# Layer 1 of a routed kernel: planning two slots' rows in the first slot, and writing nine slots out

## The edit

In slot 0 `plan_rows` moves from behind the slot's result to directly behind `plan_slots`, and ScalarE waits for the plan and the pads in slot 0, behind the squares of slot 1, where it then issues the load of slot 2's rows. The root of slot 1 moves from slot 0 to behind slot 1's Relu. The first nine slots are written out instead of seven, and in all of them the rows of slot i + 2 are asked for at the end of slot i. In slot 1 the transposes of slot 2 move from the middle of the product to before its last part, and their copy stands ahead of the gate.

```diff
--- before.py
+++ after.py
@@ -67,6 +67,7 @@
 Y_ROWS = (SLOTS + AHEAD) * P
 LATE = 2, 4, 6
 LATE_LOADS = 5, 7, 9
+WRITTEN = 9
 
 
 G = C
@@ -1289,7 +1290,7 @@
         keep["first"][n] for n in FIRST + FIRST_PAIRS + FIRST_PLAIN)
     SCALE, GATE = 9, 13
 
-    def loop(eng, body, written=LATE[-1] + 1):
+    def loop(eng, body, written=WRITTEN):
 
         for i in range(written):
             body(i, i % 2, i // 2)
@@ -1304,7 +1305,7 @@
 
         return eng.snap((used // 2) * 2)
 
-    def loop_nested(eng, body, written=LATE[-1] + 1):
+    def loop_nested(eng, body, written=WRITTEN):
 
         for i in range(written):
             body(i, i % 2, i // 2)
@@ -1388,21 +1389,20 @@
             act.wait_ge(s_xfree[q], turn + CREDIT)
             act.dma_start(x_in[:, q, :], io["sorted_rows"][bass.ds(row, P), :]).then_inc(s_xin[q], 16)
 
-        def norm(i, q, turn):
+        def sum_squares(i, q, turn):
 
             act.wait_ge(s_xin[q], 16 * (turn + 1) + CREDIT)
             if not is_slot(i, 0):
                 act.wait_ge(s_gate, GATE * (i - 1) + CREDIT)
             act.wait_ge(s_ssq, i + CREDIT)
             act.activation(square[:, :], x_in[:, q, 0:HD], ACT.Square, accum_out=col[:, q, 15:16]).then_inc(s_ssq, 1)
+
+        def root(i, q):
             act.wait_ge(s_ssq, i + 1 + CREDIT)
             act.activation(col[:, q, 0:1], col[:, q, 15:16], ACT.Sqrt).then_inc(s_root, 1)
 
         def body(i, q, turn):
-            if is_slot(i, 1):
-                act.wait_ge(s_plan, SLOT_STEPS + ROW_STEPS)
-                act.wait_ge(s_pads, 16 * E)
-            if not is_slot(i, 0) and late(i) is None:
+            if not isinstance(i, int):
                 load_x(i + 1, 1 - q, turn if q == 0 else turn + 1)
             half = KF // 2
             for g in range(0 if is_slot(i, 0) else 2):
@@ -1412,19 +1412,27 @@
                 hid = hid_t if late(i) is None else hid_d[:, late(i), :, :]
                 act.activation(hid[:, half * g:half * (g + 1), :], p_h[g][:, :, :], ACT.Relu).then_inc(s_relu, 1)
 
+            if is_slot(i, 1):
+                root(1, 1)
             act.wait_ge(s_arg, i + 1 + CREDIT)
             act.wait_ge(s_exp, i + CREDIT)
             act.activation(ex[:, :], lg[:, q, :], ACT.Exp, bias=col[:, q, 9:10],
                            accum_out=col[:, q, 10:11]).then_inc(s_exp, 1)
-            norm(i + 1, 1 - q, turn if q == 0 else turn + 1)
-            if isinstance(i, int) and late(i + 1) is not None:
+            sum_squares(i + 1, 1 - q, turn if q == 0 else turn + 1)
+            if is_slot(i, 0):
+                act.wait_ge(s_plan, SLOT_STEPS + ROW_STEPS)
+                act.wait_ge(s_pads, 16 * E)
+            else:
+                root(i + 1, 1 - q)
+            if isinstance(i, int) and i < WRITTEN - 1:
                 load_x(i + 2, q, turn + 1)
             act.wait_ge(s_y, i + 1 + CREDIT)
             if late(i) is not None:
                 act.sem_inc(s_out[q], 16)
                 return
             act.dma_start(io["y_rows"][bass.ds(place(i, shifted) * P, P), :], y_row[:, q, :]).then_inc(s_out[q], 16)
-        norm(0, 0, 0)
+        sum_squares(0, 0, 0)
+        root(0, 0)
         act.wait_ge(keep["s_redo"], REDO)
         shifted = act.value_load(shift[0:1, 0:1], min_val=0, max_val=AHEAD)
         rows_stored(act, keep["s_sc"])
@@ -1491,10 +1499,12 @@
             scale(i, q)
             if is_slot(i, 0):
                 plan_slots(dve, keep, s_plan)
-            if late(i) is not None:
+                plan_rows(dve, keep, s_plan)
+            turned_first = is_slot(i, 1) or late(i) is not None
+            if turned_first:
                 x_evac(i + 1, 1 - q)
             gate(i, q)
-            if not is_slot(i, 0) and late(i) is None:
+            if not (is_slot(i, 0) or turned_first):
                 x_evac(i + 1, 1 - q)
             dve.wait_ge(s_o, i + 1 + CREDIT)
             logits_out(i, q)
@@ -1503,8 +1513,6 @@
                 return
             dve.wait_ge(s_out[q], 16 * turn + CREDIT)
             dve.tensor_scalar(y_row[:, q, :], p_o[:, 0:HD], col[:, q, 12:13], None, ALU.mult).then_inc(s_y, 1)
-            if is_slot(i, 0):
-                plan_rows(dve, keep, s_plan)
 
         dve.wait_ge(keep["s_redo"], REDO)
         shifted = dve.value_load(shift[0:1, 0:1], min_val=0, max_val=AHEAD)
@@ -1547,7 +1555,7 @@
             for m in range(KF):
                 if m % (KF // 2) == 0:
                     pe.wait_ge(s_relu, 2 * i + m // (KF // 2) + 1 + CREDIT)
-                if m == 4 and not first:
+                if m == (KF - 1 if is_slot(i, 1) else KF // 2) and not first:
                     x_transposes(i + 1, 1 - q, turn if q == 0 else turn + 1)
                 if late(i) is None:
                     ins = pe.matmul(p_o[:, :], hid_t[:, m, :],
```

## The computation

```python
# attention, for each step t
cur = einsum('bhd,bhe->bhde', u * k[t], v[t])
y[t] = einsum('bhd,bhde->bhe', r[t], state + cur)
state = w[t][..., None] * state + einsum('bhd,bhe->bhde', k[t], v[t])

# layer 1: x is (3072, 384), w1 (8, 384, 1024), w2 (8, 1024, 384)
xn = x / (norm(x) + 1e-6); en = emb / (norm(emb) + 1e-6)
logits = xn @ en.T / tau
expert = argmax(logits, axis=1)
probs = softmax(logits); gate = probs[token, expert]
out[token] = gate * (relu(x[token] @ w1[expert]) @ w2[expert])

# layer 2: logits = x @ w_gate, pairs (token, expert) taken in falling order,
# each expert up to 384 tokens; out[token] = relu(x @ w1b[e]) @ w2b[e]
```

## The kernel as it stood

| what | value |
|---|---|
| median of 3 runs | 791.71 us (791.42 to 795.25) |
| the profiled execution's own time | 792.33 us |
| its span | 790.6 us |
| PE busy | 766.0 us (97%) |
| PEld busy | 563.0 us (71%) |
| DVE busy | 431.7 us (55%) |
| ACT busy | 323.6 us (41%) |
| POOL busy | 144.4 us (18%) |
| chain of waits that ended last | PE 53%, issue 14%, DMA 6%, DVE 4%, POOL 2% |
| p_h L1541 and p_o L1553 in that chain | 17% and 15% |

### One profiled run, no edit

The page is one execution under the profiler, slowest core; times in us unless marked ns, Lnnn a source line. Parts: engine busy times, 40 slices in busy tenths (PEclk is TensorE's granted clock), DMA queues, the critical chain, the costliest instruction groups (busy, mean ns, idle before and its releaser), DMA issues.

```text
span 790.6 us, 17026 instructions
## 1 busy us (share of the span) xinstructions
PE 766.0 (97%) x6016; PEld 563.0 (71%) x6017; DVE 431.7 (55%) x1161; ACT 323.6 (41%) x818; POOL 144.4 (18%) x152
## 2 busy tenths in 40 slices
PE   8999999996999999999999988999999999999997
PEld 7778888785888887778877765856656565665654
DVE  8999999844332333323333258575768677673000
ACT  5879797844444434444344420112121211112120
POOL 5131444340000000000000000112223130403201
PEclk9999999999999999999999999999999999999999
DMA  8989999636689775757665513341505052437100
GB/s 284 330 269 385 312 384 330 226 135 254 243 296 323 245 254 190 268 196 231 213 238 185 195 33 110 112 170 51 200 21 200 28 199 84 141 140 250 41 21 32
DMA packets 71977, 154.45 MB, mean 195 GB/s; under 512 B 5016, under 2 KB 40224, under 8 KB 71904
## 3 DMA queue, kind: packets, MB, share of 16 engines
q1 hardware_dynamic: 57072, 118.75, 42.4%
q0 software_dynamic: 6912, 23.75, 8.8%
q10 hardware_dynamic: 7920, 10.99, 4.2%
HBM read 134.78 MB, written 18.69 MB: 194 GB/s over the span
## 4 chain that ended last, share of the span: by engine, by line
PE 53%; issue 14%; DMA 6%; DVE 4%; POOL 2%; ACTq 0%; ACT 0%; POOLq 0%; DVEq 0%
PE p_h L1541 17%; PE p_o L1553 15%; PE p_gh L2047 7%; PE p_go L2077 7%; DMA out<-o_row,table 4%; POOL g_in L1735 2%; PE p_turn L1519 1%; PE p_search L2000 1%; DVE reach L1835 1%; DMA g_in<-y_rows,table 1%; PE p_gh L2061 1%; PE p_go L2090 1%; DMA sorted_rows<-rows,pos 1%; PE p_o L1557 1%; POOL out L1745 1%
## 5 line engine op out<-in xcount | busy, mean ns | idle before, releaser
L1541 PEld LDWEIGHTS p_h<-x_t,w1s 128*128 128x128 f32 x1248 | 144.6, 194 | 7.6 <-issue 1.2
L1541 PE MATMUL p_h<-x_t,w1s 128*128 128x128 f32 x1248 | 145.2, 277 | 1.1 <-issue 1.1
L1553 PE MATMUL p_o<-w2s,hid_t 128*128 (+1 forms) x384 | 134.3, 493 | 2.7 <-ACT hid_t L1413 2.7
L2077 PE MATMUL p_go<-w2s,g_hid 128*128 128x384 f32 x384 | 131.4, 489 | 0.0
L2047 PE MATMUL p_gh<-g_t,w1s 128*128 128x384 f32 x366 | 126.4, 494 | 0.0
L2077 PEld LDWEIGHTS p_go<-w2s,g_hid 128*128 128x128 f32 x384 | 70.4, 190 | 42.4
L1553 PEld LDWEIGHTS p_o<-w2s,hid_t 128*128 128x128 f32 x384 | 69.3, 190 | 43.2 <-issue 2.9
L2047 PEld LDWEIGHTS p_gh<-g_t,w1s 128*128 128x128 f32 x366 | 66.7, 190 | 43.8 <-issue 6.1
L1413 ACT ACTIVATE hid_t<-p_h 128x512 f32<-128x512 f32 x46 | 27.4, 597 | 127.8 <-PE p_h L1541 120.1
L1786 ACT ACTIVATE g_hid<-p_gh 128x384 f32<-128x384 f32 x64 | 31.4, 490 | 110.3 <-PE p_gh L2047 106.4
L1735 POOL DMA_INDIRECT g_in<-y_rows,table x24 | 29.2, 1217 | 247.5 <-DVE table L1906 142.8
(11 more groups left out here) (281 smaller groups left out, 1060.5 us busy)
## 6 DMA issues: line engine op xcount, KB each, us to landing
w1s<-in_w SPq DMA_DIRECT2D x28, 1536.0 KB, 6.4
kr_t<-in_kr_t SPq DMA_DIRECT2D x24, 512.0 KB, 6.0
w2t<-in_w_t SPq DMA_DIRECT2D x16, 768.0 KB
w1s<-in_w1b SPq DMA_DIRECT2D x8, 1536.0 KB, 6.5
w2s<-in_w2b SPq DMA_DIRECT2D x8, 1536.0 KB, 9.9
w2s<-in_w POOLq DMA_DIRECT2D x12, 768.0 KB, 6.5
w_pad<-in_w_t SPq DMA_DIRECT2D x24, 256.0 KB, 8.7
v_pad<-in_v_pad SPq DMA_DIRECT2D x24, 256.0 KB, 9.4
```

Of the source, the lines that this page charges most:

```text
L1541: ins = pe.matmul(p_h[g][:, m, :], w1s[:, q, a, f:f + P], x_t[:, q, a, :], start=(a == 0), stop=(a == KD - 1))
L1553: ins = pe.matmul(p_o[:, :], hid_t[:, m, :], w2s[:, bass.ds(half, 1), m, :].rearrange("p o n -> p (o n)"), start=(m == 0), stop=(m == KF - 1))
L2077: ins = pe.matmul(p_o[n % 2][:, :], hid[:, m, i * P:(i + 1) * P], w2s[:, p % 2, m, 0:HD], start=(m == 0), stop=(m == KF - 1))
```

## Measured

The edit saved 1.0% of the run time.

| | before | after |
|---|---|---|
| median of 6 runs | 791.84 us | 785.68 us (784.01 to 786.82) |
| ratio to before, 95% interval | | 0.9899 (0.9875 to 0.9922) |
| span of the profiled execution | 790.6 us | 783.2 us |
| layer 1, slot 1's first product to the last product's end | 285.49 us | 278.42 us |
| from there to the end | 325.23 us | 324.81 us |

The medians differ by 6.2 us, the spans by 7.4, and by the ratio 791.84 us would become 783.8. Part of the spread comes from other stages: the start of slot 1's first product alone moved from 179.9 to 182.2 us between two kernels that are the same up to there, with a granted clock of 1.00 in the first 60 us of the one and 0.94 in those of the other. The length of layer 1 in the trace leaves these stages out, and the gain is read from it: it lost 285.49 - 278.42 = 7.07 us. Each such length is that of one execution.

The account below looks back on a forecast made before the run. TensorE, busy 97% of the span, was taken as the bound, so only its pauses could be won. 4.4 - 1.0 + 1.5 = 4.9 us took 791.7 to 786.8 us, range 784.0 to 790.5.

Parts of the forecast that it names:

- Slot 1: the request at about 184.2, the rows on the way for 7.4 us again, 4.4 us won: Slot 1: request at about 184.2 once the buffer frees, rows land at 191.6, slot 2 starts about 192.9 instead of 197.28.
- About 1 us is given back in slot 2, whose late product is too short to hide slot 3's rows: Slot 2: slot 3's rows asked for at about 193.6, only two microseconds sooner, not four; about 1 us lost.
- The later requests hardly move, since they follow the same roots on ScalarE: Later written-out slots: asking for rows at the slot's end hardly changes request times; no term in the sum.
- Behind slot 8 the loop's pause stays and the clock holds: 1.5 us won: Loop entry moved behind slot 8's full product: 1.13 us pause stays, slot 7's 7.07 us product no longer slowed; 1.5 us won.
- Nothing behind layer 1 takes it back: After layer 1: no gain is lost, as weights are asked for by TensorE's progress.

## Afterwards

### Why the prediction was right in direction and too small

The forecast was 4.9 us won, 791.7 to 786.8 us, in a range of 784.0 to 790.5. Measured were 791.84 to 785.68 us; by the ratio of 0.9899 (0.9875 to 0.9922) the time is 783.8, just under that range, and in the traces layer 1 became 7.07 us shorter. **The main cause is the early plan in slot 0: the request for slot 2's rows, and slot 1's Relu behind it, go out sooner.** TensorE's wait for that Relu fell from 2.72 to 1.26 us and its wait of 3.29 us for the rows went away; together these are the 4.74 us by which slot 2 started sooner. With the change's parts in slots 0 and 1 alone, layer 1 was 5.27 us shorter than before. With the plan early, but slot 2's transposes put back into the middle of the product, or slot 1's root put back into slot 0, slot 2 still started 4.72 and 5.20 us sooner. With everything in place but the row plan put back behind slot 0's result, 3.19 of the 7.07 us were lost again, 1.9 us by TensorE's longer wait for the Relu and 1.4 us by a lower clock behind that wait, which does not follow every such wait (last section). The rest came from later slots, and that is where the sum was wrong.

- *Slot 1: the request at about 184.2, the rows on the way for 7.4 us again, 4.4 us won.* The size was nearly right (4.74 us by slot 2's start), in part by luck, since two errors cancel. The request went out at 185.05, since it had to wait for the last store of zeros, which landed at 184.25, and not only for the free buffer. The rows were faster: 5.8 us instead of 7.3. And they were no longer what slot 2 waited for: in the four kernels with the plan early and the transposes late, slot 2 started 5.87 to 5.88 us behind the start of slot 1's second product, whether the rows took 4.7 or 5.8 us, so that it hung on the Relu. In the five kernels in which this request precedes the 1.5 MB load of slot 3's weights (issued at 185.6 to 185.8) the rows took 4.7 to 5.8 us; in the three in which it follows that load, 6.2, 7.3 and 7.3 us. The Trainium skill says in "DMA: Bandwidth & Descriptors", section "Issuing engines are not separate DMA queues", that transfers started by different engines run on the same 16 DMA engines and interleave; by that rule, rows asked for behind the weights share with them for longer, and these landings agree.
- *About 1 us is given back in slot 2, whose late product is too short to hide slot 3's rows.* The request did come at 193.58, as forecast, but its rows took only 2.9 us and TensorE did not wait at the transposes of 198.91; 0.11 us was given back.
- *The later requests hardly move, since they follow the same roots on ScalarE.* This step failed. The request does not wait for the root: slot 4's rows were asked for at 201.96 us, and the root's activation ran at 202.38. In the program before, the request stood at the head of the next slot, behind the wait for VectorE's copy of the gate, and the row number was read only then. After the change slot 4's request came 1.05 us sooner against slot 3's first product, and slot 6's 0.98 us sooner against slot 5's. For slot 6 this paid: TensorE's wait for its rows, 0.82, 1.42 and 1.45 us in the three kernels with the request at its old place, is in none of the five with the new one, and slot 6 won 1.02 us. For slot 4 it did not: its rows took 5.5 to 5.7 us in those three kernels and 6.4 to 6.9 us in the five, which ate what the sooner request gave. TensorE's wait for them was 0.17 to 0.36 us in the three and between none and 0.51 us in the five, so that the 0.35 us won there in the kernel after lie within the scatter.
- *Behind slot 8 the loop's pause stays and the clock holds: 1.5 us won.* The clock held (slot 7's first product 5.60 instead of 7.07 us), but the pause went too: slot 7 started 1.06 us sooner, and nothing was seen at slot 9. In the three kernels with seven slots written out TensorE paused 1.12 to 1.13 us ahead of slot 7, behind a short product; in the five with nine it paused at neither place by more than 0.07 us. The Trainium skill has in "Advanced Engine Details and Errata", section "Sequencer Loop", a sequencer that pushes engine instructions into a queue and goes on reading; a loop's entry hidden behind a full queued product agrees with that, though no run here shows the queue itself. The faster product paid nothing: a new wait of 1.25 us for slot 8's rows came behind it, and slot 7 took 12.51 us before and 12.47 after. So slots 7 and 8 together brought 1.10 us, from the pause that the forecast had kept.
- *What writing out nine slots is worth.* Alone it gave 0.17 us in layer 1 and no change in time (ratio 0.9997, 0.9975 to 1.0018). Slot 7 started 0.49 us sooner and not 1.06, since slot 6's rows happened to take longer, and slot 8's rows then came 1.61 us late: slot 7 took 12.83 us. With the sooner requests it was worth 1.37 us: that much the kernel after lost with seven written out, where the slow product came with the pause. The forecast had put a price on each and none on their meeting.
- *The transposes' place and the root's.* Put back one at a time, each left layer 1 within 0.25 us of the kernel after. The root's place shows no price. The transposes in mid-product cost 0.42 us, which a sooner Relu hid in that run. They cover more when the rows are late: with the plan late, TensorE did not wait for the rows in slot 1 either, and slot 2 still started 1.45 us sooner than before the change, in spite of the lower clock. So the early plan or the late transposes will each hide the rows, but for 0.44 us at most, and only the early plan shortens the wait for the Relu. The late transposes with nothing else were not run, nor was the Relu put ahead of the request.
- *Nothing behind layer 1 takes it back.* This held: 325.23 us before, 324.81 after. A pause in the first products behind the layer, 0.97 to 1.07 us in the three kernels with seven slots written out, is in none of the five with nine; it was not forecast, and no run shows what set it.

Added up from the starts of the slots: 4.74 - 0.11 + 0.35 - 0.03 + 1.02 + 1.06 + 0.04 = 7.07 us, against the forecast 4.4 - 1.0 + 0 + 1.5 = 4.9. The give-back that did not come (0.9 us) and the wait for slot 6's rows (1.0 us) make most of the difference; slots 1 and 4 add 0.3 us each, and the loop's term fell 0.4 us short.

### What to carry to other kernels

When a request moves, look up everything that it waits for, what stands behind it on its engine, and what large transfer it now precedes or follows; its landing time is not a constant to carry over. Slot 4's rows, asked for 1.05 us sooner, took about as much longer, while slot 6's did not. Removing a pause or a slow product is worth only what the next input allows: here slot 7's slow product went, a wait for slot 8's rows came, and the slot stayed as long as it was. A transfer that stands behind an activation in an engine's program need not wait for that activation to run; look at the issue's own time in the timeline.

### What the runs showed of the hardware

The price of a pause of TensorE could not be read from its length. Pauses of 1.13 and 1.12 us ahead of slot 7, in the kernel before and in the kernel after with seven slots written out, were followed by a product of 7.07 and 7.25 us, with the granted clock near the lower level (0.52 over the first 3.2 us and 3.3 us). A pause of 1.13 us at the same place, in the kernel with the parts in slots 0 and 1 alone, was followed by 5.62 us. In slot 1 a wait of 3.14 us was followed by a product at a mean of 0.77 with the plan late, while behind the wait of 1.26 us in the kernel after the clock stayed at 1.00.

Nor did the code decide it. The kernel before and the one with nine slots written out and nothing else are the same up to slot 7, and in slot 1 both waited 2.72 us for the Relu. The first kept the full clock and went through half the product in 2.87 us; the second took 4.26 us (timeline, then TensorE's window over that half in the first and in the second):

```profile
190.40 4.26 PE L1553 MATMUL p_o<-w2s,hid_t 128*128 128x392 f32 x8 [2.72 <-ACT hid_t L1413]
```

```profile
188.10:191.00 2.90, 2.87 (x8) 1.00 1.01 386
```

```profile
190.40:194.70 4.30, 4.26 (x8) 0.66 1.02 394
```

What decided it is not shown. The lower clock cost nothing there: the wait for slot 2's rows that followed was 1.88 us instead of 3.29, and slot 2 started at 17.37 us against 17.40.
